# Attention products in the four quarters of the array, and one pair of heads moved by a slot

## The chip, the core and the metric

The kernel runs on one core of a Trainium2 chip. Its engines work side by side and are held in order by semaphores: TensorE (PE in the profile; PEld is its weight loader), VectorE (DVE), ScalarE (ACT), GpSimd (POOL), and SyncE (SP), which here only issues DMAs. The metric is the device time of one execution in microseconds.

## The reference

Attention without a score matrix, then two dense layers, each of two products:

```python
q_s = softmax of q over its 64 columns             # q, k, v: 4 batches, 8 heads, 576 tokens, 64
k_s = softmax of k over the 576 tokens
kv  = einsum('bhsd,bhse->bhde', k_s, v)            # 64 x 64 for each head
x   = einsum('bhsd,bhde->bhse', q_s, kv)           # the "attention product"
x   = x as 2304 tokens x 512 (heads side by side)
h   = x @ w_in;  g = max(h, 0) + log1p(exp(-abs(h)));            x = g @ w_out     # layer 1, 512 -> 2048 -> 512
h   = x @ w_in2; g = where(h > 0, h, exp(min(h, 0)) - 1);        out = g @ w_out2  # layer 2
```

## The kernel before

**Layers.** The 2304 tokens are worked in five tiles of 512, 512, 512, 384 and 384 columns, first all of layer 1 (g = 0 to 4), then all of layer 2 (g = 5 to 9). A tile has 16 slots f, one for each block of 128 hidden columns. In slot f PE does hidden(g, f), 12 matmuls (each operand is split in a high and a low part, and three of the four products are taken), and then down(g, f-2), 12 more. ScalarE and VectorE turn h into g in between (softplus or elu; line 697 writes the high part, line 700 the whole), POOL takes the low part (g_low). hidden uses two banks of PSUM in turn, so hidden(f) waits until VectorE is done with slot f-2 (`after_all(pe, g_done, n - 1)`). At the end of a tile the next tile's x is split into high and low, column block by column block, by ScalarE (line 487) and VectorE (line 673).

**Attention.** The heads go in pairs, four for each batch: pairs 0 to 3 (batch 0) before the layers start, pairs 4 to 15 (batches 1 to 3) inside tiles 0, 1 and 2 of layer 1. `UNIT_AT[g]` names the slot `at` in which each pair starts; its steps follow slot by slot:

- at: VectorE takes the maxima of k and q (lines 613 and 650), POOL subtracts q's
- at + 1: PE transposes k's maxima (k_max_transpose, at the end of the slot), VectorE finishes them, ScalarE takes exp of q
- at + 2: PE spreads them (k_max_broadcast); VectorE sums q and subtracts from k; ScalarE takes exp of k, POOL scales q
- at + 3: PE makes kv (kv_product, line 832: 12 fp32 matmuls, the two heads in the two column halves of the array), then, at the end of the slot, turns q (q_transpose, line 817); VectorE scales kv into a block of 128x128 (line 640) whose other two quarters are zero; ScalarE copies the turned q into qT (line 462)
- at + 4: PE does x_product right behind hidden: one fp32 matmul of 128x128 over 512 tokens (line 841) and one over the 64 that are left of the batch's 576 (line 843), so both heads of a pair at once; ScalarE copies both results into x (lines 482 and 484)

The order on each engine is written out by hand: in a slot, each engine does its steps in the order of its own loop over f. VectorE does the steps of the pairs ahead of its softplus. ScalarE does them behind it, and in tile 0 behind two casts of weights (line 441) in most slots. A pair with at + 4 = 16 has its x_product behind the tile's last q_transpose, ahead of down(14), and its copy behind the loop over the slots; the last column block of the next tile's x is split behind that.

**Loads.** SP issues k, q and v of the pairs one pair after another. Pairs 4 to 7 have two homes in turn; pairs 8 to 15 share one, so k (line 276) and v (line 296) of a pair wait for the kv_product of the pair before, and its q (line 286) for that pair's q_transpose.

PSUM has eight banks of 512 columns: four for y, two for h, and two (u0 and u1) for all the steps of attention.

Of the kernel before, what the change touches and what calls it, by code (L numbers as in the profile page):

```python
# [8 lines left out]
F32 = mybir.dt.float32  # L9
F32R = mybir.dt.float32r  # L10

P = 128
# [3 lines left out]
def build(nc, q, k, v, w_in, w_out, w_in2, w_out2, out):  # L16
    B, H, S, D = q.shape
    DM, DF = w_in.shape
    PAIRS = H // 2
# [4 lines left out]
    QJ = S // P  # L24
    MAIN = QJ * P
    LEFT = S - MAIN
    V1 = D + 1
    W = J * 2 * D
    VW = 2 * J * V1
# [6 lines left out]
    SIZES = (512, 512, 512, 384, 384)  # L36
    TILES = len(SIZES)
    STARTS = [sum(SIZES[:i]) for i in range(TILES)]
    UNIT_AT = [(3, 6, 9, 12), (0, 4, 8, 12), (0, 4, 8, 12)]

    LEFT_AT = [(0, 1), (0, 13)]

# [21 lines left out]
    with ExitStack() as ctx:  # L64
# [112 lines left out]
        def q_turned(what):  # L177
            return y_bank[2] if what in range(PAIRS) else u_bank[1]

        def x_main(u):  # L180
            return y_bank[3] if u < PAIRS else u_bank[0]

        k_in = [sem(f"k_in{i}") for i in range(6)]
        q_in = [sem(f"q_in{i}") for i in range(7)]
# [8 lines left out]
        qmax_done, qsub_done, qexp_done, qsum_done = sem("qmax_done"), sem("qsub_done"), sem("qexp_done"), sem("qsum_done")  # L193
        qden_done, qrec_done, qmul_done = sem("qden_done"), sem("qrec_done"), sem("qmul_done")
        qtr_done, qT_done, x_done, xT_done = sem("qtr_done"), sem("qT_done"), sem("x_done"), sem("xT_done")
        xhi_done, xlo_done = sem("xhi_done"), sem("xlo_done")
        h_ready, folded, exp_done, activated = sem("h_ready"), sem("folded"), sem("exp_done"), sem("activated")
        g_done, ghi_done, glo_done, g_used = sem("g_done"), sem("ghi_done"), sem("glo_done"), sem("g_used")
# [3 lines left out]
            if count > 0:  # L202
                eng.wait_ge(s, count)

        def x_count(u, part):

            return u + 1 if u < PAIRS else PAIRS + 2 + 2 * (u - PAIRS) + part

        def copied(u, part):

            return 2 + 2 * (u - PAIRS) + part

        def main_at(b):
            return b * S + b % 2 * LEFT
# [222 lines left out]
        def _(act):  # L437
# [20 lines left out]

            def qT_copy(u):
                act.wait_ge(qtr_done, Q_AT[u] + 1)  # L460
                after_all(act, x_done, x_count(u - 1, 0) if u else 0)
                nc.scalar.copy(qT[:], q_turned(u)).then_inc(qT_done, 1)

            def leftT_copy(n):
                act.wait_ge(qtr_done, Q_AT[f"L{n}"] + 1)
                if n:
                    act.wait_ge(x_done, x_count(2 * PAIRS - 1, 1))
                nc.scalar.copy(leftT[:].rearrange("p g b t -> p (g b t)"), q_turned(f"L{n}")).then_inc(qT_done, 1)

            def x_first(u):  # L470
                act.wait_ge(x_done, x_count(u, 0))
                nc.scalar.copy(x_hi[:, u, :], x_main(u)).then_inc(xhi_done, 1)

            def x_first_last():
                act.wait_ge(x_done, PAIRS + 1)
# [1 line left out]
                               u_bank[1][:, 0:PAIRS * LEFT].rearrange("p (g t) -> p g t", g=PAIRS)).then_inc(xT_done, 1)  # L477

            def x_copy(u):
                b, pair = u // PAIRS, u % PAIRS  # L480
                act.wait_ge(x_done, x_count(u, 0))
                nc.scalar.copy(xy[:, pair, main_at(b):main_at(b) + MAIN], x_main(u)).then_inc(xT_done, 1)
                act.wait_ge(x_done, x_count(u, 1))
                nc.scalar.copy(xy[:, pair, left_at(b):left_at(b) + LEFT], u_bank[1][:, 0:LEFT]).then_inc(xT_done, 1)

            def split_high(g, kk):
                nc.scalar.copy(x_hi[:, kk, 0:size(g)], tile_cols(g, kk)).then_inc(xhi_done, 1)
# [62 lines left out]
            for g in range(2 * TILES):  # L550
                t = size(g)
                for f in range(FB):
                    n = g * FB + f
                    if g == TILES:
                        for what in LATER.get(FB + f, ()):
                            w_high(1, PLACE[1][what])
                    if f == FB - 1 and g < 2 * TILES - 1:

                        act.wait_ge(h_ready, n + 1)
                        if g + 1 >= TILES:  # L560
                            evacuated(act, g + 1)
                        elif units(g):
                            act.wait_ge(xT_done, copied(units(g)[-2][0], 1))
                        for kk in range(KB - 1 if units(g) else KB):
                            split_high(g + 1, kk)
                    (softplus if g < TILES else elu)(n, t)
                    if f == 0 and g > 0:
                        (y_copy if g <= TILES else out_copy)(g - 1)
                    if g == 0:
                        for i in FIRST_SLOTS.get(f + 1, ()):  # L570
                            w_high(0, i)
                    if g == TILES - 1:
                        for what in LATER[f]:
                            w_high(1, PLACE[1][what])
                    for u, at in units(g):
                        if f == at + 1:
                            q_exp(u)
                        if f == at + 2:
                            k_exp(u)
                        if f == at + 3:  # L580
                            qT_copy(u)
                        if f == at + 4:
                            x_copy(u)
                    for m, (tile, at) in enumerate(LEFT_AT):
                        if g == tile and f == at + 1:
                            q_exp(f"L{m}")
                    if g == 0 and f == 4:
                        leftT_copy(0)
                    if g == 0 and f == 5:
                        x_first_last()  # L590
                    if g == 1 and f == 1:
                        leftT_copy(1)
                if units(g):
                    u = units(g)[-1][0]
                    x_copy(u)
                    act.wait_ge(xT_done, copied(u, 1))
# [7 lines left out]
        def _(dve):  # L604
# [29 lines left out]
            def kv_normalise(u):  # L634
                kv_factors(u)
                dve.wait_ge(krec_done, u + 1)
                dve.wait_ge(x_done, max(PAIRS + 1, x_count(u - PAIRS, 1)))
                for h in (0, 1):
                    rows = slice(h * D, (h + 1) * D)
                    nc.vector.tensor_scalar(kv[rows, u % PAIRS, rows], kv_sums(u)[rows, 0:D], k_stat[rows, 2:3], None,  # L640
                                            ALU.mult).then_inc(kv_done, 1)

            def q_maximum(what):
                n = Q_AT[what]
# [19 lines left out]

            def x_first_low(u):
                dve.wait_ge(xhi_done, u + 1)
                nc.vector.tensor_tensor(x_lo[:, u, :], x_main(u), x_hi[:, u, :].bitcast(F32),
                                        ALU.subtract).then_inc(xlo_done, 1)

            def split_low(g, kk):  # L670
# [70 lines left out]
            for g in range(2 * TILES):  # L741
                for f in range(FB):
                    n = g * FB + f
                    for u, at in units(g):
                        if f == at:
                            k_maximum(u)
                            q_maximum(u)
                        if f == at + 1:
                            k_maximum_whole(u)
                        if f == at + 2:  # L750
                            q_sums(u)
                            q_factors(u)
# [12 lines left out]
                    (softplus if g < TILES else elu)(n, size(g))  # L765
                    if f == 0 and g > 0:
                        (y_copy if g <= TILES else out_copy)(g - 1)
                if units(g):
                    split_low(g + 1, KB - 1)
            out_copy(2 * TILES - 1)  # L770
# [2 lines left out]
        def _(pe):  # L773
# [27 lines left out]
            def q_transpose(what):  # L801
# [5 lines left out]
                elif what == PAIRS:  # L807
                    pe.wait_ge(xT_done, 1)
                elif what == "L1":
                    pe.wait_ge(xT_done, copied(2 * PAIRS - 1, 1))  # L810
                elif what == 2 * PAIRS:
                    pe.wait_ge(qT_done, Q_AT["L1"] + 1)
                else:
                    pe.wait_ge(xT_done, copied(what - 1, 1))
# [208 lines left out]
```

## Time and profile before

| | |
|---|---|
| median of 3 runs (lowest, highest) | 861.97 us (861.34, 862.36) |
| the profiled execution | 861.24 us |
| its span, first to last instruction | 859.2 us |
| busy in the span: PE / PEld | 99% / 85% |
| busy: DVE / ACT / POOL | 38% / 39% / 36% |

A matmul's row gives when it starts and how long it takes from end to end; matmuls overlap, the next one starts before the one ahead has left the array, so the distance between starts tells what one costs. In the timeline, instructions of one line that follow without a gap stand in one row with their count, and the row's time is from the first start to the last end. An fp32 matmul stands as two entries, its two passes.

### The profile page before, as it was taken

How to read it: one execution, taken by the hardware profiler on the slowest of the kernel's cores; microseconds unless marked ns; L12 is line 12 of the kernel's file. 1: busy time of each engine (PE TensorE's matmuls, PEld its weight loads, DVE VectorE, ACT ScalarE, POOL GpSimd, SP SyncE). 2: the span in 40 equal slices, each digit the busy share in tenths (PEclk: the TensorE clock that was granted, in tenths of full speed). 3: DMA queues.
4: the chain of work that ended last, by engine and by line, in shares of the span. 5: the costliest groups of instructions: out<-in, count | busy, mean ns of one | idle time of the engine just before them, and what ended most of it. 6: DMA issues, size and time to landing. Idle time of an engine off the chain costs nothing.

```text
span 859.2 us, 11129 instructions
## 1 busy us (share of the span) xinstructions
PE 849.0 (99%) x4374; PEld 727.0 (85%) x4374; DVE 325.2 (38%) x550; ACT 337.2 (39%) x610; POOL 307.9 (36%) x273
## 2 busy tenths in 40 slices
PE   8999999999999999999999999999999999999998
PEld 6787778877787779999998888888888888999996
DVE  5554565444544442223224222422242224223222
ACT  4856545343543444334666222322232223223221
POOL 4987633223233221222787422222222222222221
PEclk9999999999999999999999999999999999999999
DMA  9972101011111100001443000100010001001000
GB/s 194 278 210 54 40 1 41 20 28 34 40 40 40 41 1 1 2 1 41 132 123 99 0 1 1 50 0 1 1 50 0 1 1 50 1 0 37 1 1 37
DMA packets 68787, 36.35 MB, mean 42 GB/s; under 512 B 58241, under 2 KB 58241, under 8 KB 68737
## 3 DMA queue, kind: packets, MB, share of 16 engines
q1 hardware_dynamic: 67536, 35.14, 16.0%
q8 instruction: 34, 0.56, 0.3%
q10 hardware_dynamic: 1200, 0.52, 0.2%
q14 instruction: 17, 0.13, 0.1%
HBM read 30.93 MB, written 4.72 MB: 41 GB/s over the span
## 4 chain that ended last, share of the span: by engine, by line
PE 98%; DMA 0%; DVE 0%; ACT 0%; issue 0%; SPq 0%; DVEq 0%
PE h L876 30%; PE y L894 16%; PE y L911 15%; PE h L881 15%; PE y L898 8%; PE y L915 8%; PE u L841 1%; PE u L832 1%; PE u L817 1%; PE h L861 1%; PE u L861 1%; DMA xy<-in_k_dram 0%; PE y L841 0%; PE y L832 0%; PE h L777 0%; PE y L785 0%
## 5 line engine op out<-in xcount | busy, mean ns | idle before, releaser
L396 POOL TENSOR_TENSOR g_lo<-fold,g_hi 128x512 fp32r<-128x512 f32 (+1 forms) x160 | 188.9, 1181 | 487.9 <-DVE fold L710 286.1
L876 PE MATMUL h<-x_hi,w_hi 128*128 128x512 f32 (+1 forms) x464 | 171.6, 370 | 0.0
L876 PE MATMUL h<-x_hi,w_lo 128*128 128x512 f32 (+1 forms) x464 | 170.7, 368 | 0.0
L707 DVE SCALAR_TENSOR_TENSOR g_hi<-fold,h 128x512 fp32r<-128x512 f32 (+1 forms) x80 | 50.7, 634 | 268.1 <-PE y L915 234.0
L514 ACT ACTIVATE fold<-h 128x512 f32<-128x512 f32 (+1 forms) x80 | 44.4, 555 | 260.7 <-PE h L881 260.7
L881 PE MATMUL h<-x_lo,w_hi 128*128 128x512 f32 (+1 forms) x464 | 113.7, 366 | 0.0
L504 ACT ACTIVATE fold<-h 128x512 f32<-128x512 f32 (+1 forms) x78 | 43.2, 554 | 174.3 <-PE h L881 173.6
L697 DVE SCALAR_TENSOR_TENSOR g_hi<-h,fold 128x512 fp32r<-128x512 f32 (+1 forms) x78 | 49.5, 635 | 143.7 <-PE y L898 116.5
L876 PEld LDWEIGHTS h<-x_hi,w_hi 128*128 128x128 f32 x464 | 87.1, 188 | 11.6
L876 PEld LDWEIGHTS h<-x_hi,w_lo 128*128 128x128 f32 x464 | 87.1, 188 | 11.2
L881 PEld LDWEIGHTS h<-x_lo,w_hi 128*128 128x128 f32 x464 | 85.0, 188 | 10.8
L894 PE MATMUL y<-g_hi,w_hi 128*128 128x512 f32 (+1 forms) x240 | 91.0, 379 | 0.0
L894 PE MATMUL y<-g_hi,w_lo 128*128 128x512 f32 (+1 forms) x240 | 88.3, 368 | 0.0
L911 PE MATMUL y<-w_lo,g_hi 128*128 128x512 f32 x216 | 84.4, 391 | 0.0
L911 PE MATMUL y<-w_hi,g_hi 128*128 128x512 f32 x216 | 84.3, 390 | 0.0
L391 POOL TENSOR_TENSOR w_lo<-w_raw,w_hi 128x512 fp32r<-128x512 f32 x48 | 61.1, 1292 | 12.9 <-ACT w_hi L441 12.9
L876 PE MATMUL h<-x_hi,w_hi_last 128*128 128x512 f32 (+1 forms) x160 | 59.4, 371 | 0.0
L898 PE MATMUL y<-g_lo,w_hi 128*128 128x512 f32 (+1 forms) x240 | 59.1, 368 | 0.0
L876 PE MATMUL h<-x_hi,w_lo_last 128*128 128x512 f32 (+1 forms) x160 | 59.0, 369 | 0.0
L915 PE MATMUL y<-w_hi,g_lo 128*128 128x512 f32 x216 | 59.0, 390 | 0.0
L710 DVE SCALAR_TENSOR_TENSOR fold<-fold,h 128x512 f32<-128x512 f32 (+1 forms) x80 | 50.7, 634 | 2.8
L700 DVE SCALAR_TENSOR_TENSOR fold<-h,fold 128x512 f32<-128x512 f32 (+1 forms) x78 | 49.6, 636 | 2.7
(129 smaller groups left out, 1218.9 us busy)
## 6 DMA issues: line engine op xcount, KB each, us to landing
w_raw<-in_moe_w_in_dram SPq DMA_DIRECT2D x24, 256.0 KB, 4.0
w_raw<-in_moe_w_out_dram SPq DMA_DIRECT2D x24, 256.0 KB, 3.8
out_dram<-ubuf SPq DMA_DIRECT2D x15, 256.0 KB, 3.1
ubuf<-in_k_dram SPq DMA_DIRECT2D x20, 144.0 KB, 2.9
ubuf<-in_v_dram SPq DMA_DIRECT2D x20, 144.0 KB, 3.2
ubuf<-in_q_dram SPq DMA_DIRECT2D x20, 128.0 KB, 2.8
early<-in_moe_w_in_dram SPq DMA_DIRECT2D x8, 256.0 KB, 3.8
early<-in_moe_w_out_dram SPq DMA_DIRECT2D x8, 256.0 KB, 4.7
```

The costliest lines, as they stand in the source:

```text
L391: nc.gpsimd.tensor_tensor(lo, raw, hi.bitcast(F32), ALU.subtract).then_inc(wlo_done, 1)
L396: nc.gpsimd.tensor_tensor(g_lo[:, n % 2, 0:t], fold[:, n % 2, 0:t], g_hi[:, n % 2, 0:t].bitcast(F32), ALU.subtract).then_inc(glo_done, 1)
L697: nc.vector.scalar_tensor_tensor(out=g_hi[:, n % 2, 0:t], in0=h, scalar=0.0, in1=a, op0=ALU.max, op1=ALU.add).then_inc(ghi_done, 1)
L700: nc.vector.scalar_tensor_tensor(out=a, in0=h, scalar=0.0, in1=a, op0=ALU.max, op1=ALU.add).then_inc(g_done, 1)
L707: nc.vector.scalar_tensor_tensor(out=g_hi[:, n % 2, 0:t], in0=a, scalar=-1.0, in1=h, op0=ALU.add, op1=ALU.max).then_inc(ghi_done, 1)
L710: nc.vector.scalar_tensor_tensor(out=a, in0=a, scalar=-1.0, in1=h, op0=ALU.add, op1=ALU.max).then_inc(g_done, 1)
L876: nc.tensor.matmul(hidden_bank(n)[:, 0:t], w(f // 4, kk)[:, f_cols(f)], x_hi[:, kk, 0:t], start=(kk == 0 and w is w_in_hi), stop=False)
L881: last = nc.tensor.matmul(hidden_bank(n)[:, 0:t], w_in_hi(f // 4, kk)[:, f_cols(f)], x_lo[:, kk, 0:t], start=False, stop=(kk == KB - 1))
L894: nc.tensor.matmul(y_bank[nb][:, 0:t], w(f)[:, nb * P:(nb + 1) * P], g_hi[:, n % 2, 0:t], start=(f == 0 and w is w_out_hi), stop=False)
L898: last = nc.tensor.matmul(y_bank[nb][:, 0:t], w_out_hi(f)[:, nb * P:(nb + 1) * P], g_lo[:, n % 2, 0:t], start=False, stop=(f == FB - 1))
L911: nc.tensor.matmul(y_bank[m], g_hi[:, n % 2, m * P:(m + 1) * P], w(f), start=(f == 0 and w is w_out_hi), stop=False)
L915: return nc.tensor.matmul(y_bank[m], g_lo[:, n % 2, m * P:(m + 1) * P], w_out_hi(f), start=False, stop=(f == FB - 1))
```

## The change

The block kv no longer has zeros. VectorE writes each head's 64x64 factor twice, side by side, so all four quarters of the 128x128 block hold a factor: rows 0 to 63 that of the first head, rows 64 to 127 that of the second. For pairs 4 to 15 x_product is six matmuls of 64x64 in place of two of 128x128. Head h uses the h-th half of the rows and writes bank u0 or u1; the first 288 tokens of the batch go to the first half of the columns, the other 288 to the second half. Batches of odd number have their left 64 tokens in front, the others at the end.

The copies out of PSUM are now two of 64x288 on ScalarE (first head) and two of 64x288 on VectorE (second head), the latter with a semaphore of their own (xT_dve). VectorE does them behind its softplus of slot at + 4, or of slot 15 where there is no later one. Steps that waited for ScalarE's copies now wait for both engines' or for the one that frees the bank.

In tiles 1 and 2 the last pair starts in slot 11 instead of 12, so all its steps are one slot earlier and its x_product stands in slot 15, behind hidden(15). Tile 0 keeps 12. Pairs 0 to 3 are computed as before.

```diff
-    UNIT_AT = [(3, 6, 9, 12), (0, 4, 8, 12), (0, 4, 8, 12)]
+    UNIT_AT = [(3, 6, 9, 12), (0, 4, 8, 11), (0, 4, 8, 11)]
...
             def x_copy(u):                                   # ScalarE
                 b, pair = u // PAIRS, u % PAIRS
-                act.wait_ge(x_done, x_count(u, 0))
-                nc.scalar.copy(xy[:, pair, main_at(b):main_at(b) + MAIN], x_main(u)).then_inc(xT_done, 1)
-                act.wait_ge(x_done, x_count(u, 1))
-                nc.scalar.copy(xy[:, pair, left_at(b):left_at(b) + LEFT], u_bank[1][:, 0:LEFT]).then_inc(xT_done, 1)
+                act.wait_ge(x_done, x_count(u))
+                for i in (0, 1):
+                    nc.scalar.copy(xy[0:D, pair, half_cols(b, i)], u_bank[0][i * D:(i + 1) * D, 0:HALF]).then_inc(xT_done, 1)
...
             def kv_normalise(u):                             # VectorE
-                for h in (0, 1):
-                    rows = slice(h * D, (h + 1) * D)
-                    nc.vector.tensor_scalar(kv[rows, u % PAIRS, rows], kv_sums(u)[rows, 0:D], k_stat[rows, 2:3], None,
+                for i in (0, 1):
+                    nc.vector.tensor_scalar(kv[:, u % PAIRS, i * D:(i + 1) * D], kv_sums(u)[:, 0:D], k_stat[:, 2:3], None,
                                             ALU.mult).then_inc(kv_done, 1)
+            def x_copy(u):                                   # VectorE
+                b, pair = u // PAIRS, u % PAIRS
+                dve.wait_ge(x_done, x_count(u))
+                for i in (0, 1):
+                    nc.vector.tensor_copy(xy[D:P, pair, half_cols(b, i)],
+                                          u_bank[1][i * D:(i + 1) * D, 0:HALF]).then_inc(xT_dve, 1)
...
             def k_max_transpose(u):                          # PE
                 if u > PAIRS:
-                    pe.wait_ge(xT_done, copied(u - 1, 0))
+                    pe.wait_ge(xT_done, act_copied(u - 1))
...
             def x_product(u):                                # PE, pairs 4 to 15
-                nc.tensor.matmul(x_main(u), kv[:, u % PAIRS, :], qT[:], start=True, stop=True).then_inc(x_done, 1)
-                if u >= PAIRS:
-                    nc.tensor.matmul(u_bank[1][:, 0:LEFT], kv[:, u % PAIRS, :], leftT[:, u % PAIRS, u // PAIRS % 2, :],
+                odd = u // PAIRS % 2
+                rest = HALF - LEFT
+                rows = [slice(h * D, (h + 1) * D) for h in (0, 1)]
+                words = [[kv[r, u % PAIRS, i * D:(i + 1) * D] for i in (0, 1)] for r in rows]
+                banks = [[u_bank[h][i * D:(i + 1) * D] for i in (0, 1)] for h in (0, 1)]
+                for h in (0, 1):
+                    nc.tensor.matmul(banks[h][odd][:, 0:HALF], words[h][odd], qT[rows[h], odd * rest:odd * rest + HALF],
+                                     start=True, stop=True).then_inc(x_done, 1)
+                    nc.tensor.matmul(banks[h][1 - odd][:, (1 - odd) * rest:(1 - odd) * rest + LEFT], words[h][1 - odd],
+                                     leftT[rows[h], u % PAIRS, odd, :], start=True, stop=True)
+                for h in (0, 1):
+                    nc.tensor.matmul(banks[h][1 - odd][:, odd * LEFT:odd * LEFT + rest], words[h][1 - odd],
+                                     qT[rows[h], (1 - odd) * HALF:(1 - odd) * HALF + rest],
                                      start=True, stop=True).then_inc(x_done, 1)
```

## Rows read from the trace of the kernel before

**Rows 1.** The page: busy time and share of each engine; the chain's shares.
```profile
PE 849.0 (99%) x4374; PEld 727.0 (85%) x4374; DVE 325.2 (38%) x550; ACT 337.2 (39%) x610; POOL 307.9 (36%) x273
...
PE 98%; DMA 0%; DVE 0%; ACT 0%; issue 0%; SPq 0%; DVEq 0%
```

**Rows 2.** Windows, tile 1: stretch and length, busy time by engine, granted clock, DMA.
```profile
126.00:226.00 100.00, 99.23 (x525) 79.48 (x524) 48.52 (x82) 43.47 (x75) 29.58 (x25) 1.00 0.15 35
```

**Rows 3.** Timeline, PE, slot 7 of tile 0: start, time, engine, line, operation, count.
```profile
62.74 1.07 PE L881 MATMUL h<-x_lo,w_hi 128*128 128x512 f32 x4
63.65 1.02 PE L841 MATMUL u<-qT,kv 128*128 128x512 f32 x2
64.51 0.33 PE L843 MATMUL u<-leftT,kv 128*128 128x64 f32 x2
64.65 0.48 PE L894 MATMUL y<-g_hi,w_hi 128*128 128x512 f32 x1
64.97 0.39 PE L894 MATMUL y<-g_hi,w_lo 128*128 128x512 f32 x1
```

**Rows 4.** Single lines of the kernel: count, ns shortest/median/longest, first and last start.
```profile
L841 PE MATMUL u<-qT,kv x24: 591/592/668, 63.7 to 320.4; 128*128 128x512 f32 x24
...
L832 PE MATMUL u<-ubuf x240: 219/222/272, 56.8 to 315.5; 96*64 96x65 f32 x120
```

**Rows 5.** Timeline around a kv_product, tile 0; the x2 row from a narrower window.
```profile
55.77 1.07 PE L881 MATMUL h<-x_lo,w_hi 128*128 128x512 f32 x4
56.77 0.78 PEld L832 LDWEIGHTS u<-ubuf 96*64 96x64 f32 x24 [0.35 <-issue]
56.77 0.92 PE L832 MATMUL u<-ubuf 96*64 96x65 f32 x24
...
56.77 0.28 PE L832 MATMUL u<-ubuf 96*64 96x65 f32 x2
...
57.62 0.50 PE L894 MATMUL y<-g_hi,w_hi 128*128 128x512 f32 x1
57.96 0.40 PE L894 MATMUL y<-g_hi,w_lo 128*128 128x512 f32 x1
```

**Rows 6.** Timeline, the end of tile 1.
```profile
218.66 0.60 PE L817 MATMUL u<-ident,ubuf 128*128 128x128 f32 x4
...
219.29 0.59 ACT L462 COPY qT<-u 128x512 f32<-128x512 f32 x1 [0.76 <-PE u L817]
...
220.02 1.10 PE L841 MATMUL u<-qT,kv 128*128 128x512 f32 x2 [0.77 <-ACT qT L462]
...
221.09 0.48 PE L894 MATMUL y<-g_hi,w_hi_last 128*128 128x512 f32 x1
...
221.41 0.39 PE L894 MATMUL y<-g_hi,w_lo_last 128*128 128x512 f32 x1
```

**Rows 7.** Timeline, slot 7 of tile 0: ScalarE's copies and the transpose behind them.
```profile
65.68 1.12 ACT L441 CAST w_hi_last<-early 128x512 fp32r<-128x512 f32 x2
...
66.71 0.58 ACT L482 COPY xy<-u 128x512 f32<-128x512 f32 x1
67.19 0.21 ACT L484 COPY xy<-u 128x64 f32<-128x64 f32 x1
...
67.40 0.14 PEld L795 LDWEIGHTS u<-ident,k_max 96*128 96x128 f32 x1 [0.18 <-issue]
```

**Rows 8.** Timeline, tile 1 slots 11 to 13; the row at 298.51 is tile 2's.
```profile
194.55 1.25 SPq L286 DMA_DIRECT2D ubuf<-in_q_dram  x2
...
198.68 0.69 DVE L650 TENSOR_REDUCE q_stat<-ubuf 128x8 f32<-128x512 f32 x1 [1.59 <-DMA ubuf<-in_q_dram]
...
200.94 0.39 PE L876 MATMUL h<-x_hi,w_hi_last 128*128 128x512 f32 x1
...
201.21 0.69 DVE L697 SCALAR_TENSOR_TENSOR g_hi<-h,fold 128x512 fp32r<-128x512 f32 x1 [1.84 <-PE y L898]
...
298.51 0.69 DVE L650 TENSOR_REDUCE q_stat<-ubuf 128x8 f32<-128x512 f32 x1 [1.52 <-DMA ubuf<-in_q_dram]
```

More of the change, by code:

```diff
@@ L26, in build @@
     LEFT = S - MAIN
+    HALF = S // 2
     V1 = D + 1
@@ L178, in q_turned @@
             return y_bank[2] if what in range(PAIRS) else u_bank[1]
-        def x_main(u):
-            return y_bank[3] if u < PAIRS else u_bank[0]
+        x_main = y_bank[3]
         k_in = [sem(f"k_in{i}") for i in range(6)]
@@ L195, in build @@
         qtr_done, qT_done, x_done, xT_done = sem("qtr_done"), sem("qT_done"), sem("x_done"), sem("xT_done")
+        xT_dve = sem("xT_dve")
         xhi_done, xlo_done = sem("xhi_done"), sem("xlo_done")
@@ L203, in after_all, with x_count, act_copied, dve_copied @@
                 eng.wait_ge(s, count)
[L205 to L211, printed above, removed]
+        def x_count(u):
+            return u + 1 if u < PAIRS else PAIRS + 1 + 4 * (u - PAIRS + 1)
+        def act_copied(u):
+            return 1 + 2 * (u - PAIRS + 1)
+        def dve_copied(u):
+            return 2 * (u - PAIRS + 1)
+        def half_cols(b, i):
+            return slice(b * S + i * HALF, b * S + (i + 1) * HALF)
         def main_at(b):
@@ L460, in qT_copy @@
                 act.wait_ge(qtr_done, Q_AT[u] + 1)
-                after_all(act, x_done, x_count(u - 1, 0) if u else 0)
+                after_all(act, x_done, x_count(u - 1) if u else 0)
                 nc.scalar.copy(qT[:], q_turned(u)).then_inc(qT_done, 1)
@@ L466, in leftT_copy @@
                 if n:
-                    act.wait_ge(x_done, x_count(2 * PAIRS - 1, 1))
+                    act.wait_ge(x_done, x_count(2 * PAIRS - 1))
                 nc.scalar.copy(leftT[:].rearrange("p g b t -> p (g b t)"), q_turned(f"L{n}")).then_inc(qT_done, 1)
             def x_first(u):
-                act.wait_ge(x_done, x_count(u, 0))
-                nc.scalar.copy(x_hi[:, u, :], x_main(u)).then_inc(xhi_done, 1)
+                act.wait_ge(x_done, x_count(u))
+                nc.scalar.copy(x_hi[:, u, :], x_main).then_inc(xhi_done, 1)
             def x_first_last():
@@ L480, in x_copy @@
                 b, pair = u // PAIRS, u % PAIRS
-                act.wait_ge(x_done, x_count(u, 0))
-                nc.scalar.copy(xy[:, pair, main_at(b):main_at(b) + MAIN], x_main(u)).then_inc(xT_done, 1)
-                act.wait_ge(x_done, x_count(u, 1))
-                nc.scalar.copy(xy[:, pair, left_at(b):left_at(b) + LEFT], u_bank[1][:, 0:LEFT]).then_inc(xT_done, 1)
+                act.wait_ge(x_done, x_count(u))
+                for i in (0, 1):
+                    nc.scalar.copy(xy[0:D, pair, half_cols(b, i)], u_bank[0][i * D:(i + 1) * D, 0:HALF]).then_inc(xT_done, 1)
             def split_high(g, kk):
@@ L562, in _ @@
                         elif units(g):
-                            act.wait_ge(xT_done, copied(units(g)[-2][0], 1))
+                            act.wait_ge(xT_done, act_copied(units(g)[-2][0]))
+                            act.wait_ge(xT_dve, dve_copied(units(g)[-2][0]))
                         for kk in range(KB - 1 if units(g) else KB):
@@ L593, in _ @@
                 if units(g):
-                    u = units(g)[-1][0]
-                    x_copy(u)
-                    act.wait_ge(xT_done, copied(u, 1))
+                    u, at = units(g)[-1]
+                    if at + 4 == FB:
+                        x_copy(u)
+                    act.wait_ge(xT_done, act_copied(u))
+                    act.wait_ge(xT_dve, dve_copied(u))
                     split_high(g + 1, KB - 1)
@@ L636, in kv_normalise @@
                 dve.wait_ge(krec_done, u + 1)
-                dve.wait_ge(x_done, max(PAIRS + 1, x_count(u - PAIRS, 1)))
-                for h in (0, 1):
-                    rows = slice(h * D, (h + 1) * D)
-                    nc.vector.tensor_scalar(kv[rows, u % PAIRS, rows], kv_sums(u)[rows, 0:D], k_stat[rows, 2:3], None,
+                dve.wait_ge(x_done, max(PAIRS + 1, x_count(u - PAIRS)))
+                for i in (0, 1):
+                    nc.vector.tensor_scalar(kv[:, u % PAIRS, i * D:(i + 1) * D], kv_sums(u)[:, 0:D], k_stat[:, 2:3], None,
                                             ALU.mult).then_inc(kv_done, 1)
+            def x_copy(u):
[4 more added lines that the diff above has]
+                                          u_bank[1][i * D:(i + 1) * D, 0:HALF]).then_inc(xT_dve, 1)
             def q_maximum(what):
@@ L666, in x_first_low @@
                 dve.wait_ge(xhi_done, u + 1)
-                nc.vector.tensor_tensor(x_lo[:, u, :], x_main(u), x_hi[:, u, :].bitcast(F32),
+                nc.vector.tensor_tensor(x_lo[:, u, :], x_main, x_hi[:, u, :].bitcast(F32),
                                         ALU.subtract).then_inc(xlo_done, 1)
@@ L767, in _ @@
                         (y_copy if g <= TILES else out_copy)(g - 1)
+                    for u, at in units(g):
+                        if f == min(at + 4, FB - 1):
+                            x_copy(u)
                 if units(g):
@@ L809, in q_transpose @@
                 elif what == "L1":
-                    pe.wait_ge(xT_done, copied(2 * PAIRS - 1, 1))
+                    pe.wait_ge(xT_dve, dve_copied(2 * PAIRS - 1))
                 elif what == 2 * PAIRS:
@@ L813, in q_transpose @@
                 else:
-                    pe.wait_ge(xT_done, copied(what - 1, 1))
+                    pe.wait_ge(xT_dve, dve_copied(what - 1))
                 src = q_of(what).rearrange("p (j h) d -> p j (h d)", h=2)
@@ L840, in x_product @@
                     after_all(pe, xlo_done, u)
-                nc.tensor.matmul(x_main(u), kv[:, u % PAIRS, :], qT[:], start=True, stop=True).then_inc(x_done, 1)
-                if u >= PAIRS:
-                    nc.tensor.matmul(u_bank[1][:, 0:LEFT], kv[:, u % PAIRS, :], leftT[:, u % PAIRS, u // PAIRS % 2, :],
+                if u < PAIRS:
+                    nc.tensor.matmul(x_main, kv[:, u, :], qT[:], start=True, stop=True).then_inc(x_done, 1)
+                    return
+                odd = u // PAIRS % 2
[11 more added lines that the diff above has]
+                                     qT[rows[h], (1 - odd) * HALF:(1 - odd) * HALF + rest],
                                      start=True, stop=True).then_inc(x_done, 1)
```

## The prediction, made before the result was known

> **What bounds the kernel now.** I read the page first. TensorE (PE) is busy 99% of the span and the chain of work that ended last is PE for 98% [rows 1]; a stretch of one tile shows the granted clock at 1.00, the 2.4 GHz level, with VectorE and ScalarE under half busy [rows 2]. So what counts is PE time alone: its own instructions, its drains, and the few places where PE waits. Then the timeline, at the four places that the diff touches.
>
> First, one attention product of batches 1 to 3 (x_product). Each fp32 matmul shows as two passes: 12 products make 24 entries on line 841 [rows 4]. In a regular slot the first pass starts at 63.65, straight behind the layer's matmuls, which follow each other at (1.07 - 0.39) / 3 = 0.227 us; the second matmul of the following down product starts at 64.97, so the first one streams from 64.97 - 0.23 = 64.74 [rows 3]. The product costs 64.74 - 63.65 = 1.09 us. Of it, 512 columns take two passes of 0.43 us each ((1.02 - 0.59) between the two starts, 0.59 being the length of one [rows 3, 4]), that is 0.84 ns per column and pass, and the 64 left columns two more.
>
> Second, kv_product (line 832), the only work here in halves of the array (96x64). The last full matmul starts at 55.77 + 1.07 - 0.39 = 56.45 and the next could follow at 56.68; the next full one streams from 57.96 - 0.23 = 57.73: 1.05 us in all. Its 24 passes of 0.22 us start within 0.92 - 0.22 = 0.70 us, 0.03 us apart on average, and the first two, of 0.27, start 0.28 - 0.27 = 0.01 us apart [rows 4, 5]. One pass of 65 columns takes 65 x 0.84 = 0.054 us alone, so two passes run at a time. What is left, 1.05 - 0.70 = 0.35 us, is the price of entering and leaving the halves: about 0.15 in front (its row has the loader idle, and the first passes are 0.05 longer than the others for a load that nothing hides), and 0.21 behind (the last pass starts at 56.77 + 0.70 and streams to 57.52).
>
> Third, the end of a tile with units. The last pair's q_transpose is followed directly by its x_product, with no hidden product between: the copy of qT (219.29, 0.59 us) must end first. Four transposes of 128 columns, 128 x 0.84 = 0.11 us each, stream from 218.66 to 219.10; the down product behind the attention product streams from 221.41 - 0.23 = 221.18 [rows 6]. From 219.10 to 221.18 is 2.08 us, against 1.09 in a regular slot: about 1.0 us of waiting, at three boundaries.
>
> **The change, part by part.**
>
> *Quarters (12 products).* Removed: 1.09 us. Added: six matmuls of 64x64, in the order issued A (head 0, 288 columns), B (head 0, its 64 left ones), C and D (the same for head 1), E and F (the other 224 of either head); so each of the four quarters (head, half of the tokens) streams 288 columns, in two passes. Per quarter 288 x 0.84 x 2 = 0.48 us. The trace shows two column halves at a time [rows 5] and nothing in row halves. Bounds: all four quarters together, 0.48 + 0.02 for staggered starts = 0.50 us; heads one after the other, 0.98; and strictly in the order issued, where a second pass waits for the first of its quarter and holds up all behind it, 1.17: the passes in turn are A1 at 0, A2 at 0.24 with the small B1, B2 ending issue at 0.29, C1 at 0.30, C2 at 0.54, D1, D2 to 0.60, then the 224-column passes at 0.60, 0.79, 0.79 and 0.98, the last ending at 1.17 us. To each comes the 0.35 us for entering and leaving, since the product was a full-array one and is now in between two of them. I take 0.50: the nearest row has a pass that waits for its own half's first pass overtaken by the other half's, which is what the six matmuls need. The cost is 0.85, a gain of 0.24 us in each regular slot (bounds: -0.24 to +0.43).
>
> The Trainium skill, "TensorE: Matmul & The Clock Gate", Part 3, The mechanism, says that matmuls start and end strictly in program order, with no reordering. The rows speak against it as far as halves go: two passes of one matmul stand next to each other in the program and cannot share a half, yet the first two recorded starts are 0.01 us apart. By that rule the product would cost 1.52 us and not 0.85; it is the third rival. The same page (Measured speedup) gives 3.07 for four row tiles where 4 would be perfect; as an estimate, 4 x 0.48 / 3.07 = 0.63 us of stream, and a sum 1.5 us smaller than mine. No run here shows it.
>
> *The copies out of PSUM.* Before: ScalarE, 512 columns in 0.58 us and 64 in 0.21. After: ScalarE two of 64x288, by the line between these two about 0.40 each, VectorE two of the same size, under the 0.69 of a 512-column instruction [rows 7, 8]. VectorE's come behind its softplus of the slot and are wanted two slots later (q_transpose) or by the last split of a tile; with VectorE under half busy [rows 2] I cost them at nothing; without the cover it would be 0.8 us a unit. ScalarE's are wanted sooner in tile 0, where units stand three slots apart: k_max_transpose of the next pair closes the same slot. There the first copy ends at 66.71 + 0.58 = 67.29 and the weight load of that transpose starts at 67.40, idle 0.18 before [rows 7]: it already waits for the copy. Now it waits for both copies: the second starts when about 0.30 of the first is gone and ends at 66.71 + 0.30 + 0.40 = 67.41, 0.11 later, because ScalarE has two weight casts ahead of it whatever PE does. So in this slot the 0.24 is not gained and 0.11 is lost: 0.35 us. That holds where casts precede the copy, slots 7 and 10 of tile 0: 0.70 us. (Bounds: nothing, to 1.0 if the copies were 0.55 each.)
>
> *The factors into kv.* Two VectorE operations of 128x64 for two of 64x64: the same columns, no change.
>
> *The last pair one slot earlier, tiles 1 and 2.* Its x_product now stands behind hidden(15), which takes 2.7 us and hides the qT copy, as in every regular slot. At these two boundaries 2.08 becomes 0.85: 2 x 1.23 = 2.46 us. The last split, which waits for both engines' copies, keeps cover: two down products (5.4 us) and the first matmuls of the next tile lie between. In tile 0 the boundary keeps its wait; the drain hides in it: qT is ready at 219.98 [rows 6], then 0.05 of loading, 0.50, and 0.21 of leaving: 220.74 against 221.18, 0.4 us.
>
> What moves with the pair: its maxima on VectorE, q_subtract and q_multiply on POOL, exponentials on ScalarE, k_max transpose and broadcast on PE. Its loads keep their triggers in SP's queue (k and v behind the previous pair's kv_product, q behind its q_transpose), because all pairs from 8 on share one buffer; the next tile's first pair is loaded a slot earlier, which hurts nobody. But the wait moves: q's DMA is issued at 194.55 and VectorE starts the q maximum at 198.68, having waited 1.59 us for the data [rows 8]. Until now VectorE had finished softplus(11) by then. Now that softplus is queued behind the maximum: 198.68 + 3 x 0.69 and the gaps between, 200.8, for g of slot 11. hidden(13) needs it (bank reuse). It streams from 200.94 now [rows 8]; with one more transpose ahead of it (+0.11) and the shorter product (-0.24) it would start at 200.81. From VectorE's end to a matmul behind it about 0.2 us pass (0.11 from copy to load in [rows 7], and the load): 201.02, so 0.2 us of stall, in two tiles 0.4. (Bounds: nothing, and one for one with any later landing.) POOL's g_low(11) ends near 202.1 and is wanted after 205.
>
> **Sum.** Nine regular slots outside the boundaries x 0.24 = 2.16; boundaries 2.46 + 0.40; less 0.70 and 0.42: 3.9 us gained. The profiled execution took 861.24 around its span of 859.2; it becomes 857.3. The median of the runs shown is 0.73 above it, so 858.1.
>
> **Rivals.**
> 1. *Heads one after the other* (row halves do not overlap; no row shows that they do). Product 0.98 + 0.35 = 1.33: nine slots +0.24 each = +2.2, boundaries 2 x (1.33 - 2.08) = -1.5, tile 0's 0; the two small waits vanish, PE coming later. +0.7, 862.7: no change that can be told.
> 2. *The moved pair meets its q load.* If the load lands 1.0 us later than at 198.68, each of two tiles loses 1.0 more, and the boundary gain is mostly given back: 858.1 + 2.0 = 860.1; at 1.5, 861. For it: VectorE waits there already; against: both tiles waited alike (1.59 and 1.52 us).
> 3. *Strict order: slower.* Product 1.17 + 0.35 = 1.52: nine x 0.43 = +3.9, boundaries 2 x (1.52 - 2.08) = -1.1, tile 0's +0.2: +3.0, 865.0. It decides from a stream of about 0.91 us on (11 x 0.18 = the 2.0 of the two waits). Against it: rows 5; for it: four quarters need up to four waiting passes overtaken, kv_product one or two.
>
> **Numbers.** Forecast 0.64 (its own range 856.4 to 859.6), heads in turn 0.16, late load 0.07, strict order 0.13. This kernel's measurement can tell about 0.2%, 1.7 us. Faster: the forecast and half of the late load, 0.67; same 0.19; slower 0.14. The range reaches to the heads in turn: 856.4 to 862.8.
>
> **What would show it.** Of the quarters: the twelve passes of a product start within about 0.4 us and the down product streams 0.85 us after the layer's matmuls end; starts 0.5 us apart between heads mean rival 1, a total near 1.5 rival 3. Of the wait: no idle in front of the product at the ends of tiles 1 and 2, still some 0.8 in tile 0. Of the copies: the k_max transpose of slots 7 and 10 waits for ScalarE's second copy. Of the load: VectorE waits for q in slot 11, and hidden(13) shows a gap of 0.1 to 0.3 us. I am wrong if a product costs more than 1.0 us, or if new PE gaps appear elsewhere in tiles 0 to 2.

## The result and the profile after

| | before | changed |
|---|---|---|
| median (lowest, highest; 4 runs each) | 861.65 us (861.26, 862.36) | 857.89 us (857.41, 858.28) |
| the profiled execution, its span | 861.24, 859.2 us | 857.41, 855.3 us |
| ratio, 95% interval | | 0.995 (0.9939 to 0.9962) |

The forecast was 858.1 us, a gain of 3.9 us; measured are 3.8 by the medians and 3.9 by the spans of the profiled executions. The page of the changed kernel reads like the old one, PE at 99% and nearly alone in the chain [rows 1]:

```profile
PE 846.4 (99%) x4470; PEld 723.6 (85%) x4470; DVE 331.9 (39%) x574; ACT 338.3 (40%) x610; POOL 308.0 (36%) x273
...
PE 97%; ACT 1%; DMA 0%; DVE 0%; issue 0%; SPq 0%; DVEq 0%
```

So again the timeline has to tell. Lines have moved: the layer's low matmuls are now L920, the down product L933 and L937, k_max_transpose L819, q_transpose L841, x_product L876, L878 and L881. First the product in slot 7 of tile 0, PE (answers to [rows 3]):

```profile
63.33 0.61 PE L920 MATMUL h<-x_lo,w_hi 128*128 128x512 f32 x2
63.88 0.45 PE L876 MATMUL u<-qT,kv 64*64 64x288 f32 x1
63.88 0.27 PE L878 MATMUL u<-leftT,kv 64*64 64x64 f32 x1
63.89 0.45 PE L876 MATMUL u<-qT,kv 64*64 64x288 f32 x1
63.90 0.32 PE L878 MATMUL u<-leftT,kv 64*64 64x64 f32 x3
64.05 0.36 PE L881 MATMUL u<-qT,kv 64*64 64x224 f32 x2
64.17 0.42 PE L876 MATMUL u<-qT,kv 64*64 64x288 f32 x2
64.24 0.36 PE L881 MATMUL u<-qT,kv 64*64 64x224 f32 x2
64.53 0.50 PE L933 MATMUL y<-g_hi,w_hi 128*128 128x512 f32 x1
64.87 0.39 PE L933 MATMUL y<-g_hi,w_lo 128*128 128x512 f32 x1
```

Four passes, one for each quarter, start between 63.88 and 63.90: both column halves and both row halves work at once. The second passes of the 288 columns (64.17) start behind those of L881 (64.05), which stand after them in the program: a pass that waits for its quarter is overtaken by passes for the others. The layer's matmuls would go on at 63.33 + 0.61 - 0.39 + 0.23 = 63.78, the down product streams from 64.87 - 0.23 = 64.64. The product costs 0.86 us; it was 1.09.

The other three places follow, each a timeline. Slot 7 again, where ScalarE's copies (L495) hold up the transpose of the next pair's maxima ([rows 7]):

```profile
65.81 1.12 ACT L452 CAST w_hi_last<-early 128x512 fp32r<-128x512 f32 x2
...
66.48 1.07 PE L937 MATMUL y<-g_lo,w_hi 128*128 128x512 f32 x4
...
66.84 0.81 ACT L495 COPY xy<-u 64x288 f32<-64x288 f32 x2
...
67.76 0.14 PEld L819 LDWEIGHTS u<-ident,k_max 96*128 96x128 f32 x1 [0.64 <-issue]
...
67.79 0.27 PE L819 MATMUL u<-ident,k_max 96*128 96x96 f32 x1 [0.24 <-ACT xy L495]
```

The copies end at 67.65, the weight load follows at 67.76, with the loader idle for 0.64 us where it was 0.18. The end of tile 1 ([rows 6]):

```profile
214.69 1.07 PE L920 MATMUL h<-x_lo,w_hi_last 128*128 128x512 f32 x4
...
215.69 0.45 PE L876 MATMUL u<-qT,kv 64*64 64x288 f32 x1
...
218.30 1.07 PE L937 MATMUL y<-g_lo,w_hi_last 128*128 128x512 f32 x4
...
220.92 0.94 DVE L661 COPY xy<-u 64x288 f32<-64x288 f32 x2
...
221.02 1.07 PE L937 MATMUL y<-g_lo,w_hi_last 128*128 128x512 f32 x4
...
221.92 0.39 PE L915 MATMUL h<-x_hi,w_hi 128*128 128x512 f32 x1
...
221.95 0.62 ACT L498 CAST x_hi<-xy 128x512 fp32r<-128x512 f32 x1 [1.97 <-DVE xy L661]
```

The product follows hidden(15) at its usual distance; nothing waits for qT. The last split now starts as the next tile begins (221.95) and is still in time, since its block is the fourth. At the end of tile 0, not moved, the wait is there as before:

```profile
118.65 0.60 PE L841 MATMUL u<-ident,xy 128*128 128x128 f32 x4
...
119.28 0.58 ACT L473 COPY qT<-u 128x512 f32<-128x512 f32 x1 [0.74 <-PE u L841]
...
119.98 0.13 PEld L876 LDWEIGHTS u<-qT,kv 64*64 64x64 f32 x1 [0.97 <-issue]
```

Last, slot 11 of tile 1, where the moved pair meets its load of q, and hidden(13) behind it ([rows 8]); the last row is VectorE's in tile 2:

```profile
193.99 1.25 SPq L297 DMA_DIRECT2D ubuf<-in_q_dram  x2
...
197.94 0.69 DVE L671 TENSOR_REDUCE q_stat<-ubuf 128x8 f32<-128x512 f32 x1 [2.17 <-DMA ubuf<-in_q_dram]
...
199.25 0.69 DVE L721 SCALAR_TENSOR_TENSOR fold<-h,fold 128x512 f32<-128x512 f32 x1
...
200.15 0.25 PE L819 MATMUL u<-ident,k_max 96*128 96x96 f32 x1
...
200.18 0.47 PE L915 MATMUL h<-x_hi,w_hi_last 128*128 128x512 f32 x1
...
296.08 0.69 DVE L671 TENSOR_REDUCE q_stat<-ubuf 128x8 f32<-128x512 f32 x1 [1.97 <-DMA ubuf<-in_q_dram]
```

VectorE waits 2.17 us for the data and is done with slot 11 at 199.94; PE has no gap. From the issue of q's DMA to VectorE's start it is 3.95 us here (193.99 to 197.94) and 4.12 in tile 2 (291.96 to 296.08); before it was 4.13 and 4.06.

**Where the time came from, slot by slot.** Take the start of the last low matmul of each hidden product; the distance from one to the next is all that PE does in between. Where two kernels do the same in a slot, these distances agree to 0.02 us (0.04 in slots with a kv_product), so differences of 0.1 us can be read, which whole executions don't allow. Those that changed:

| slot of hidden (tile, f) | what lies in it | before | changed |
|---|---|---|---|
| 0: 8 and 11 | product, transpose behind casts | 6.75, 6.70 | 6.96, 6.90 |
| 0: 14; 1 and 2: 5, 9 | product (0: 14 a transpose too) | 6.71; 6.55 | 6.49; 6.33 |
| 1 and 2: 8 | kv_product, q_transpose | 7.01 | 6.97 |
| 1 and 2: 13 | product; changed: a transpose too | 6.55 | 6.49 |
| 1 and 2: 15 | changed: kv_product, q_transpose | 5.59 | 6.97 |
| next tile's 0, behind 0 / 1 / 2 | end of the tile | 11.81 / 11.81 / 11.25 | 11.40 / 9.05 / 8.49 |

The differences sum to 4.1 us; the first of these matmuls, that of hidden(4) of tile 0, came 0.14 later (44.16 against 44.02), which leaves the 3.9 of the spans.

### The profile page after: what moved, and what is told of

Its sections match the earlier page's. It is cut to its first block, busy times and chain, and to the rows that moved or that the text cites. A ratio compares the mean times of both kernels' runs of the same rounds, so it can differ in the third digit from the quotient of the medians.

```text
span 855.3 us, 11348 instructions
## 1 busy us (share of the span) xinstructions
PE 846.4 (99%) x4470; PEld 723.6 (85%) x4470; DVE 331.9 (39%) x574; ACT 338.3 (40%) x610; POOL 308.0 (36%) x273
## 4 chain that ended last, share of the span: by engine, by line
PE 97%; ACT 1%; DMA 0%; DVE 0%; issue 0%; SPq 0%; DVEq 0%
PE h L915 30%; PE y L933 16%; PE y L950 15%; PE h L920 15%; PE y L954 8%; PE y L937 7%; PE u L856 1%; PE u L841 1%; PE h L900 1%; PE u L900 1%; DMA xy<-in_k_dram 0%; PE u L876 0%; PE y L866 0%; PE y L856 0%; PE h L801 0%; PE y L809 0%
## 5 line engine op out<-in xcount | busy, mean ns | idle before, releaser
L920 PE MATMUL h<-x_lo,w_hi 128*128 128x512 f32 (+1 forms) x464 | 113.8, 367 | 0.0
L920 PEld LDWEIGHTS h<-x_lo,w_hi 128*128 128x128 f32 x464 | 85.1, 188 | 10.7
L933 PE MATMUL y<-g_hi,w_hi 128*128 128x512 f32 (+1 forms) x240 | 91.4, 381 | 0.0
L933 PE MATMUL y<-g_hi,w_lo 128*128 128x512 f32 (+1 forms) x240 | 88.5, 369 | 0.0
L937 PE MATMUL y<-g_lo,w_hi 128*128 128x512 f32 (+1 forms) x240 | 59.2, 368 | 0.0
L933 PEld LDWEIGHTS y<-g_hi,w_hi 128*128 128x128 f32 x240 | 45.1, 188 | 9.4 <-issue 3.0
```

Source lines behind the costliest of these rows:

```text
L920: last = nc.tensor.matmul(hidden_bank(n)[:, 0:t], w_in_hi(f // 4, kk)[:, f_cols(f)], x_lo[:, kk, 0:t], start=False, stop=(kk == KB - 1))
L933: nc.tensor.matmul(y_bank[nb][:, 0:t], w(f)[:, nb * P:(nb + 1) * P], g_hi[:, n % 2, 0:t], start=(f == 0 and w is w_out_hi), stop=False)
L937: last = nc.tensor.matmul(y_bank[nb][:, 0:t], w_out_hi(f)[:, nb * P:(nb + 1) * P], g_lo[:, n % 2, 0:t], start=False, stop=(f == FB - 1))
```

## Experiments

Short diffs are against the changed kernel unless it says otherwise. Slots are read as above. Each ratio is to runs of the kernel before that were timed beside that kernel (median 862.07 us for the first four, 862.03 for the next four, 861.97 for the last two). Medians of different groups can be compared to about 0.7 us only (the changed kernel gave 857.89 and, timed again, 858.57), so the causes are read from the slots.

**The two parts alone.** Quarters without the move:

```diff
-    UNIT_AT = [(3, 6, 9, 12), (0, 4, 8, 11), (0, 4, 8, 11)]
+    UNIT_AT = [(3, 6, 9, 12), (0, 4, 8, 12), (0, 4, 8, 12)]
```

> The changed kernel with the last pair of tiles 1 and 2 back in slot 12, so the quarters alone. Theory (the quarters save 0.23 us a product, the move saves the wait at two tile ends): each of the two tile ends costs 1.38 us more than in the changed kernel and gets 0.41 back, which tile 0's end shows; 1.7 to 2.0 us slower than the changed kernel, 2.0 to 2.3 us faster than the kernel before (ratio near 0.9975). Rival (the whole gain is the quarters'): the same time as the changed kernel. At the ends of tiles 1 and 2 the first pass of the product starts about 0.8 us later than its slot allows, as in tile 0.

Measured: 859.57 us, ratio to before 0.9971 (0.996 to 0.9982). The slots at the ends of tiles 1 and 2 are 11.40 and 10.84, 0.41 under those of before, as at tile 0's end. By the slots it is 1.65 us slower than the changed kernel and 2.43 faster than before, by the medians 1.7 and 2.5; the slots lie just outside both ranges. The forecast left out that slot 13 loses a transpose (0.16 us) when the pair starts later again, so an end costs 0.81 us more, not 0.97. The whole gain is not the quarters'. On PE the wait is back:

```profile
217.92 0.60 PE L841 MATMUL u<-ident,ubuf 128*128 128x128 f32 x4
219.28 0.42 PE L876 MATMUL u<-qT,kv 64*64 64x288 f32 x1 [0.77 <-ACT qT L473]
```

The move without the quarters, that is the kernel before with the `UNIT_AT` of the changed one, and ScalarE's copy behind the loop left out where slot 15 has done it:

> The kernel before with the last pair of tiles 1 and 2 in slot 11, product still in two full-array matmuls. Theory (the two parts add up): the two waits of 1.0 us at the tile ends go, nothing else changes: 1.8 to 2.0 us faster than the kernel before (ratio near 0.9978), and together with the quarters-only kernel the two gains make the 3.8 us of the changed kernel. Rival (the moved pair meets its load of q in slot 11 and pays for it in front of hidden(13)): under 1.0 us faster, with an idle weight loader there.

Measured: 860.41 us, ratio 0.9982 (0.9973 to 0.9991). The ends of tiles 1 and 2 go from 5.59 + 11.81 to 7.01 + 9.27 and from 5.59 + 11.25 to 7.01 + 8.71; from hidden(4) of tile 0 to hidden(1) of tile 3, past all attention, it is 1.89 us less. Its row for q shows a wait of 2.43 us and slot 13 no stall: 6.71, as in slot 14 of tile 0, which holds the same steps (a product, 6.55, and a transpose, 0.16):

```profile
199.73 0.69 DVE L651 TENSOR_REDUCE q_stat<-ubuf 128x8 f32<-128x512 f32 x1 [2.43 <-DMA ubuf<-in_q_dram]
```

Over the same stretch the quarters alone gain 2.43 and both together 4.08. The parts add up to within 0.25: at each of two ends the quarters gain 0.41 where the wait still stands and part of the drain hides in it, but 0.26 where the move has taken the wait away (9.27 to 9.05 and 7.01 to 6.97); against these 0.30, slot 10 of tile 0 is 0.04 longer in the kernel with the move alone. By the medians against their own runs of before (862.07) the parts are 2.5 and 1.7 us.

**The streams without entering and leaving.** All six matmuls twice:

```diff
+                (the six matmuls, without then_inc)
                 (the six matmuls)
```

> The changed kernel with the six matmuls of each of the 12 products issued twice in a row, the first six for nothing. It measures what the six cost without entering and leaving the quarters. Theory (0.50 us of streams, 0.35 of entering and leaving): 12 x 0.49 = 5.9 us slower than the changed kernel, near 863.8. Rival (little of the 0.86 us is entering and leaving, and the streams do not run four at a time): 12 x 0.8 or more, 867.5 or above.

Measured: 863.18 us, ratio 1.0014 (1.0005 to 1.0023), 5.3 us over the changed kernel, by the slots too. The second six cost 0.50 us in slots 5 and 9 of tile 1 (6.83 against 6.33) and 0.47 in those of tile 2. In slots 8 and 11 of tile 0 they cost 0.01 and 0.04: there PE waits for the copies anyway, which is why 5.9 us was too much. So about 0.50 of 0.86 us is the work of the quarters and 0.36 entering and leaving; the forecast had 0.50 and 0.35. One slot, 13 of tile 2, came out 0.86 longer: 0.47 for the second six and 0.39 of stall. It shows the late load of the prediction's second rival: VectorE starts 4.97 us after the issue of q's DMA, having waited 3.20, and PE's loader then sits idle for VectorE:

```profile
296.77 1.25 SPq L297 DMA_DIRECT2D ubuf<-in_q_dram  x2
...
301.74 0.69 DVE L671 TENSOR_REDUCE q_stat<-ubuf 128x8 f32<-128x512 f32 x1 [3.20 <-DMA ubuf<-in_q_dram]
...
303.81 0.19 PEld L924 LDWEIGHTS h<-x_hi,w_hi_last 128*128 128x128 f32 x1 [0.48 <-DVE fold L721]
```

**The order of the six.**

```diff
-                A, B (head 0: 288, left 64); C, D (head 1); E, F (224 of either head)
+                for each head: left 64, 224 (the same quarter), 288 (the other quarter)
```

> The changed kernel with the six matmuls issued in another order: for each head the 64 left columns, the 224 columns of the same quarter behind them, then the 288 of the other quarter; so two matmuls of one quarter stand next to each other. Theory (each quarter takes its passes in its own order and any number that wait can be overtaken): the same time within 0.5 us. Rival (only a few waiting passes can be overtaken, and the order in the changed kernel is what makes it work): the 288 columns start 0.3 us or more late, 2 to 5 us slower. In strict order a product would cost about 1.67 us, 10 us slower in all.

Measured: 858.35 us, ratio 0.9957 (0.9945 to 0.997); every slot within 0.015 us of the changed kernel's. The 288 columns (L881 here) start 0.01 us behind the first pass, though four passes of one quarter stand ahead of the first of them:

```profile
63.75 0.27 PE L876 MATMUL u<-leftT,kv 64*64 64x64 f32 x1
63.76 0.45 PE L881 MATMUL u<-qT,kv 64*64 64x288 f32 x1
63.77 0.27 PE L876 MATMUL u<-leftT,kv 64*64 64x64 f32 x1
63.78 0.45 PE L881 MATMUL u<-qT,kv 64*64 64x288 f32 x1
```

**ScalarE's copies ahead of the casts.**

```diff
+                    (x_copy where f == at + 4)
                     if g == 0:
                         for i in FIRST_SLOTS.get(f + 1, ()):
                             w_high(0, i)
...
-                    (x_copy where f == at + 4)
```

> The changed kernel with ScalarE's two copies of a product ahead of the slot's two weight casts in tile 0 instead of behind them. Theory (in slots 7 and 10 k_max_transpose waits for the second copy, which stands behind 1.1 us of casts): the two waits of 0.43 us go, 0.7 to 0.9 us faster than the changed kernel, near 857.1; hidden products of slots 8 and 11 end 6.5 us after the ones before them and not 6.9 to 7.0. Rival (the casts, now 0.7 us later, are late for POOL and the products that use the weights): no gain, and new idle time in front of a down product of tile 0.

Measured: 857.19 us, ratio 0.9949 (0.9936 to 0.9961). Slots 8 and 11 of tile 0 are 6.49, 0.47 and 0.41 less, with no loader idle in front of the transpose (L820 here). The casts, now behind the copies, held nothing up:

```profile
66.24 0.80 ACT L495 COPY xy<-u 64x288 f32<-64x288 f32 x2
...
66.94 1.14 ACT L452 CAST w_hi_last<-early 128x512 fp32r<-128x512 f32 x2
...
67.60 0.14 PEld L820 LDWEIGHTS u<-ident,k_max 96*128 96x128 f32 x1
```

Nothing else grew but slot 13 of tile 1, by 0.16, in which q came late again (VectorE starts 4.29 us after the issue at 193.53), with a smaller stall than above; so the slots give 0.73 us in all:

```profile
197.82 0.69 DVE L672 TENSOR_REDUCE q_stat<-ubuf 128x8 f32<-128x512 f32 x1 [2.68 <-DMA ubuf<-in_q_dram]
...
199.88 0.19 PEld L916 LDWEIGHTS h<-x_hi,w_hi_last 128*128 128x128 f32 x1 [0.27 <-DVE fold L722]
```

**Tile 0's last product inside down(14).**

```diff
             def down(g, f, between=None):
                 (eight high matmuls)
+                if between is not None:
+                    x_product(between)
                 pe.wait_ge(glo_done, n + 1)
                 (four low matmuls)
```

> The changed kernel with the last product of tile 0 placed between the high and the low part of down(14), not in front of it. Theory (in front of it PE waits 0.8 us for the copy of qT, which the eight high matmuls, 1.8 us, would hide): 0.7 us faster than the changed kernel, near 857.2, and the product there costs 0.86 us like the others. Rival (the copies and the split behind it are now late for the next tile's first hidden product): the wait moves to the fourth column block of hidden(0) of tile 1, gain under 0.3 us.

Measured: 857.68 us, ratio 0.995 (0.9936 to 0.9963). The end of tile 0 goes from 11.40 to 10.58, the 0.82 of the wait; the copies (both from 123.04) and the split still come in time, and no slot behind grows. The median is only 0.2 us under the changed kernel's first timing, as the rival had it, but in this trace hidden(4) of tile 0 came 1.1 us later, ahead of anything that the edit touches; the slots decide for the theory.

**Both.**

> Both of the last two edits. Theory: the gains add up, 1.4 to 1.6 us faster than the changed kernel, near 856.4, ratio to the kernel before near 0.9935. Rival: less than the larger of the two.

Measured: 856.80 us, ratio 0.9941 (0.9929 to 0.9954): slots 8 and 11 at 6.49, tile 0's end at 10.58, 1.70 us less in all. By the medians it was 1.1 us, no more than two executions of one kernel differ by, so both kernels were timed again side by side:

> The changed kernel itself, timed beside the next kernel on the same chip. Expected: ratio to the kernel before near 0.9953, as the slots of its trace give it (4.1 us of 861.7).

> The kernel with ScalarE's copies ahead of the casts and the last product of tile 0 inside down(14), beside the changed kernel. Theory (slot by slot it was 1.7 us shorter than the changed kernel in the trace, and what varied besides is the start-up): 1.4 to 1.8 us faster than the changed kernel in the same call, ratio to the kernel before near 0.9933. Rival (the gain in the slots is given back elsewhere): within 0.5 us of the changed kernel.

Measured: the changed kernel 858.57 us, ratio 0.9959 (0.9945 to 0.9973); with both edits 855.98 us, ratio 0.993 (0.9916 to 0.9944). The slots give 1.72 us again, as forecast; the medians give 2.6, which is outside the forecast of 1.4 to 1.8 and not explained by the slots. It is the fastest kernel here, and the edits are worth the 1.72.

**From halves to quarters.**

```diff
+                if u > PAIRS:                                    # behind kv_product(u)
+                    pe.wait_ge(xT_dve, dve_copied(u - 1))
+                    (four matmuls, 64x64 by 224 columns, one for each quarter; results not used)
```

> The changed kernel with four extra matmuls of 64x64 over 224 columns, one in each quarter, right behind kv_product (which works in two column halves over 96 rows) for the 11 pairs 5 to 15; their result is not used. It asks what it costs to go from halves to quarters. The streams are 0.375 us a time. Theory (going from one way of dividing the array to another drains it like going to or from the full array, 0.14 us and more): 11 x 0.52 = 5.7 us slower than the changed kernel. Rival (no drain between halves and quarters): 11 x 0.39 = 4.3 us slower, and an attention product put next to a kv_product would save its entering and leaving.

Measured: 863.73 us, ratio 1.0024 (1.0015 to 1.0033); each of the 11 slots is 0.58 us longer (7.55 against 6.97).

```profile
76.28 0.92 PE L856 MATMUL u<-xy 96*64 96x65 f32 x24
77.13 0.61 PE L863 MATMUL u<-qT,kv 64*64 64x224 f32 x8
77.67 0.50 PE L941 MATMUL y<-g_hi,w_hi 128*128 128x512 f32 x1
78.00 0.39 PE L941 MATMUL y<-g_hi,w_lo 128*128 128x512 f32 x1
```

The last pass of kv_product starts at 76.28 + 0.92 - 0.22 = 76.98 and streams 0.05; the quarters' first start stands at 77.13, 0.10 later, and then has its weights to load. From kv_product's first start to the second start of the down product it is 1.72 us (76.28 to 78.00), where a kv_product alone takes 1.19 (56.77 to 57.96 in [rows 5]). So the extra matmuls cost 0.53 at the place: 0.375 of streams and 0.16 of changing over, about the 0.15 that entering from the full array costs. That is the theory, not the rival. The other 0.04 of the 0.58 comes behind it, where the layer's matmuls follow each other a little less closely; why is open. By this price an attention product next to a kv_product would still drain once between them; no run places it there.

## Why the prediction was right, point by point

1. *The product, 0.85 us.* 0.86 measured, and both of its terms: about 0.50 of streams, 0.36 of entering and leaving. The other estimate of the streams, 0.63 us, was too long. The sum could be made because kv_product, in the same trace, had both the price of dividing the array and passes that overtake; what no row showed, that row halves overlap as column halves do, was the open half of the bet, and the timeline settles it. Before the run that was a choice between rivals, given 0.64. The rival of heads in turn needs starts 0.5 us apart between the heads; they are 0.01 apart. The rival of strict order fell with the second order of issue. The rule of the Trainium skill behind that rival ("TensorE: Matmul & The Clock Gate", Part 3, The mechanism: matmuls start in program order) does not agree with this trace: passes of L881 start at 64.05, those of L876 that precede them at 64.17.

2. *The move, 2.46 us at two ends.* 2.44 measured: slots 13, 15 and the next 0 together give 1.44 an end, of which 0.22 is slot 13's own product, counted under 1. What was late next, the split, had cover, and VectorE's copies (two in 0.94 us), which the sum held at nothing, delayed nothing on PE.

3. *Tile 0's end, 0.4 us.* 0.41. (By [rows 6] the copy of qT ends at 219.88; 219.98, which the sum calls the time at which qT is ready, is about where the load behind it starts.)

4. *The copies in front of k_max_transpose, 0.35 us lost in each of two slots.* The place and the mechanism were right, the size too small: 6.96 and 6.90 where 6.75 - 0.23 and 6.70 - 0.23 would have been, 0.44 and 0.43 lost. The second copy starts 0.41 us behind the first and not 0.30: two copies of 64x288 take 0.81 us from end to end, against 0.70 by the line between 64 and 512 columns. The edit that moves them ahead of the casts gives all of it back.

5. *The q load of the moved pair, 0.2 us lost in each of two tiles.* Nothing was lost in the changed kernel: slot 13 takes 6.49 in both tiles, as does slot 14 of tile 0 with the same steps. The chain was right, and the price is where it failed, by 0.2 us a tile: the maximum and softplus took 2.00 us (197.94 to 199.94) and not 2.12, and a load follows VectorE's end by 0.05 (199.83 to 199.88 with the copies ahead) and not by 0.11. Tile 2 shows it alone, since its data took as long as before (4.12 us from issue to VectorE's start); in tile 1 they also came 0.18 sooner, which is luck. That is a wait just under its cover. Ten traces have the moved pair, so 20 such loads: 18 took 3.5 to 4.1 us and cost nothing, one of 4.29 cost 0.16, and one of 4.97 cost 0.39 although PE had 0.5 us more to do meanwhile. Why a load takes longer is open.

6. *The sum.* Terms 4 and 5 were off in opposite directions (0.17 more lost, 0.4 less), the nine regular products gave 0.22 to 0.23 each and not 0.24 (0.16 less together), and the slots 8 of tiles 1 and 2 gave 0.04 each that was not in the sum. So 3.9 by the forecast and 4.1 by the slots, closer than the single terms were. That the medians give 3.8 owes something to luck too: the executions lie between 857.41 and 858.28, further apart than these terms.

## What to carry to other kernels

Where one engine is busy all the time, look for the price of a new step in a neighbour that already pays it: the halves of kv_product gave the drain and the overlap for the quarters to 0.01 us. A step made shorter gains nothing in a slot that ends with a wait for another engine; two of twelve products gained nothing and their slots even grew by 0.2 us, and one edit of order on that other engine returned it. When a step is moved forward, follow its loads: here the wait moved onto an engine with little cover left; the changed kernel did not pay for it in its two traces, two of its variants did.

## What was not expected of the hardware

Going from halves to quarters costs about what going from the whole array into halves does: 0.16 us against 0.15. Four quarters in fp32 work side by side with next to no loss: 4 x 0.48 us of streams take 0.50.

The start-up, by contrast, differs from trace to trace: the last matmul of hidden(4) of tile 0 started between 43.99 and 45.26 us, though none of the edits touches the work ahead of it. In four traces (the move alone, the six matmuls twice, the last product inside down(14), and the second timing of both edits) PE's first wait for a load of k, near 5.7 us, ended 0.4 to 0.75 us later than in the changed kernel; the rest is open. Two kernels were traced twice, with 44.16 and 44.14, and 45.07 and 45.23, and with all that follows equal to 0.01 us. So it is not shown how far one kernel's start-up varies by itself, but a difference of 1.3 us ahead of the work that an edit changes is as large as several of the effects measured here, and slots leave it out where medians of five runs cannot.
